# One core, a delta-rule attention feeding two token mixers: block transposes on VectorE in place of a second solve on TensorE

## The chip, the cores and the metric

One core of one Trainium2 chip runs the whole program. The metric is the device time of one execution in microseconds (us). The engines are named as the profile names them: PE is TensorE's matmul stream and PEld its weight loads, DVE is VectorE, ACT is ScalarE, POOL is GpSimd, SP is the queue that issues the DMAs. Each engine works through its own list of instructions in order and waits on semaphores.

## What is computed

The reference first runs a sequential delta rule, for 4 x 8 heads, 768 steps and a head size of 48:

```python
k_n = k / (np.linalg.norm(k, axis=-1, keepdims=True) + 1e-06)
for t in range(S):
    kt, vt, bt = (k_n[:, :, t], v[:, :, t], beta[:, :, t, None])
    y[:, :, t] = np.einsum('bhd,bhde->bhe', q[:, :, t], state)
    v_old = np.einsum('bhde,bhd->bhe', state, kt)
    state = state + bt[:, :, :, None] * np.einsum('bhd,bhe->bhde', kt, vt - v_old)
```

Its output, as `x` of shape 4 x 768 x 384, then goes through two dense blocks: a gated unit with a 768 x 768 spatial mix (`h = relu(x @ w_in)`, layer norm of one half, `u * v_s`, `@ w_out`), and a phase mix (`theta = x @ w_theta`, cosine and sine, two 768 x 768 token mixes, and `u + relu(u @ w_ch)`).

## The kernel before

The steps are taken in chunks of 64. A **unit** `u` is one chunk of two batches with all 8 heads: 24 units, `pair_of(u) = u % 2` and `chunk_of(u) = u // 2`. A tile is 128 partitions (two batches of 64 rows) by 8 heads times 64 columns, so 128 x 512. Within a unit the recurrence is a triangular system. Its inverse is built by doubling: `LEVELS = [2, 4, 8, 16, 32]`. Two forms of it are kept in float16, `z` and its transpose `t`. At a level `l`, PE makes `n * t` for every head (`level_w`, 8 matmuls with 128 x 128 weights), DVE masks it twice, once for each half of the partitions, into the block-diagonal `w[l]`, and PE then makes from `w[l]` both the new part of `t` (`level_t`, one matmul of 256 columns that brings the old `t` in through the identity, and 16 small ones of 64 x 64) and the new part of `z` (`level_z`, 8 matmuls). ACT copies the new part of `t` from PSUM (`turn`), DVE adds the new part of `z` to the old (`level_z`, one instruction with an operand in PSUM); at the last level ACT does it (`last_z`).

Around the inverse stand: `keys`, `key_betas`, `key_rests`, `beta_rests` on POOL (the normed keys, high halves and rests); `flip` on PE and `key_T` on ACT (their transposes); `query` on ACT (high half of q, scaled by 16) and on DVE (its rest, one `scalar_tensor_tensor` from float32); `products` on PE and `mask` on DVE (key by key and key by query); `n_highs`, `n_diags`, `a_highs` on ACT and `n_rests`, `a_rests` on POOL; `first_t` (PE transposes the first `z`); `newton`, a correction of the inverse (PE: 1 + 8 + 16 matmuls, DVE adds the identity to the PSUM result while it copies it); `z_rests`, `old_keys`, `r_full`, `solve`, `u_highs`, `u_rests`, `old_outputs`, `outputs`, `y_copy`, `y_full`, `state`, `s_full`, which form the right-hand side, solve it, make the outputs and bring the state on; and `turn_x`, `x_copy`, which hand the output to the dense part.

The work is a software pipeline written out by hand. A **body** `j` of the loop holds steps of several units: with `x = j`, the units `x`, `y = j - 1`, `n = j - 2`, `v = j - 3`, and ahead of it `f = j + 1`, `g = j + 2`, `k = j + 3`. Unit `x` runs levels 0 and 1, `y` levels 2 and 3, `n` level 4, the correction and the solve. Each engine's function (`sync`, `gpsimd`, `scalar`, `vector`, `tensor`) lists the steps of a body in an order of its own; what ties the engines together is semaphores alone. All of it is unrolled. SP's loads of k, q and v stand in one queue and wait for `k_read`, `q_rest` and `r_ready`, the signals that their buffers (two of each) are free. The norms of all keys are made in the first bodies (`norm_squares`, `norm_roots` on ACT, `norm_sums`, `norms` on DVE). The dense part follows at about 391 us of the profile (PE's `values` begins a little earlier, between the last units).

Of the kernel before, what the change touches and what calls it, by code (L numbers as in the profile page):

```python
# [152 lines left out]
def attention(nc, ctx, whole, q_dram, k_dram, v_dram, beta_dram, win_dram, xT, norm_keys, norm_small, win_raw, win, xs):  # L153
# [61 lines left out]
    q_high, q_rest = m.sem("q_high"), m.sem("q_rest")  # L215
# [68 lines left out]
    bodies = range(-4, NU + 3)  # L284

    def sync(sp):
# [3 lines left out]

        norm_load(0)
        sp.dma_start(beta, beta_dram).then_inc(beta_in, 16)
        for j in bodies:
            u = j + 4
            if live(u):
                need(sp, k_read, u - 1)
                sp.dma_start(kf[u % 2][:].rearrange("p h d -> p (h d)"), k_dram[u]).then_inc(k_in[u % 2], 16)
            u = j + 3
            if live(u):
                need(sp, q_rest, u - 1)  # L300
                sp.dma_start(qf[u % 2][:].rearrange("p n c -> p (n c)"), q_dram[u]).then_inc(q_in[u % 2], 16)
            if j == -4:
                norm_load(1)
            if j == -3:
                norm_load(2)
                sp.wait_ge(consts_half, 1)
# [4 lines left out]
            if j == -2:  # L311
                for g in range(5, len(GROUPS)):
                    norm_load(g)
            u = j + 1
            if live(u):
                need(sp, r_ready, u - 1)
                sp.dma_start(vf[u % 2][:].rearrange("p h d -> p (h d)"), v_dram[u]).then_inc(v_in[u % 2], 16)
            if j == WIN_BODY - 4:
                sp.wait_ge(summed, len(GROUPS))
                sp.dma_start(win_raw[:, LO, :].rearrange("p (k n) -> p k n", n=DF),  # L320
                             win_dram.rearrange("(k p) n -> p k n", p=P)).then_inc(win_in, 16)

    def gpsimd(pool):
# [94 lines left out]
        def key_betas(u):  # L418
            pool.wait_ge(kn_made, u + 1)
            tt(kb[:], kn[:], scale(beta_up, u), ALU.mult).then_inc(kb_made, 1)  # L420

        def beta_rests(u):
# [3 lines left out]
            tt(b_of[:, 1], kb[:], b_of[:, 0], ALU.subtract).then_inc(kb_rest, 1)  # L426

# [10 lines left out]
        for j in bodies:  # L438
            x, f, g, k, o = j, j + 1, j + 2, j + 3, j - 4
            if live(g):  # L440
                key_betas(g)
            if live(x):
                n_rests(x)
            if live(g):
                beta_rests(g)
# [4 lines left out]
            if live(x):  # L450
                a_rests(x)
            if live(k):
                key_rests(k)
            if k == 0:
                more_constants()
            if live(g):
                z_even(g)
            if live(o) and pair_of(o) == 0:
                x0_rests(o)
            if 0 <= j - WIN_BODY - 1 < 2 * KX:  # L460
                win_rests(j - WIN_BODY - 1)

    def scalar(act, values):
# [40 lines left out]
        def first_t(u):  # L504
            act.wait_ge(t_prod[u % 2], turns_of(u, -1))
# [60 lines left out]
        for j in bodies:  # L566
            x, y, n, v, f, g = j, j - 1, j - 2, j - 3, j + 1, j + 2
            if live(n):
                z_rests(n)
            if live(v) and updates(v):  # L570
                s_highs(v)
# [5 lines left out]
            if live(x):  # L577
                a_highs(x)
                turn(x, 0)
            if live(g):  # L580
                query(g)
            if g == 0:
                norm_squares(1)
            if g == 2:
                norm_squares(7)
            if live(y):
                turn(y, 3)
            if f == 0:
                norm_squares(3)
# [1203 lines left out]
```

## Time and profile before

| what | value |
|---|---|
| time, median of 3 runs | 886.49 us (885.16 to 887.18) |
| span of the profiled execution | 889.1 us |
| granted PE clock, mean | 0.981 of full |
| instructions | 31663 |
| PE matmuls | 13800 |
| busy share of the span: PE, DVE, ACT, POOL | 93%, 65%, 49%, 35% |

The profile is of one execution of its own; its span from the first to the last instruction stands beside the median of the three timed runs, which is 2.6 us less. No other time of the profiled execution is given. Shares of the span mix two stages: the attention, from about 16 to 391 us, which is many short instructions on four engines, and the dense part, which is long matmuls. Matmuls overlap one another in the pipeline, so their mean duration is not what one costs; the chain of work shows what a group of them adds.

### The profile page before, as it was taken

To read this page: it belongs to the slowest core of one execution; us is meant where nothing else is said; L and a number is where in the kernel's file an instruction comes from. 1 tells how busy PE (TensorE), PEld (TensorE's weight loads), DVE (VectorE), ACT (ScalarE), POOL (GpSimd) and SP (SyncE) were. 2 spreads that over 40 slices of the span, in tenths; PEclk is the share of its full clock that TensorE was granted. 3 is DMA by queue.
4 is the path that set the end of the run, shared out by engine and by line. 5 is a ranking of instruction groups with operands and counts; after the bars stand their busy time and mean duration, and the time that the engine had idled before them with its cause. 6 is when DMAs were issued, how large, how long until landed. Compare 5 with 4: busy or idle time off the path is not lost.

```text
span 889.1 us, 31663 instructions
## 1 busy us (share of the span) xinstructions
PE 827.0 (93%) x13800; PEld 771.4 (87%) x13800; DVE 578.7 (65%) x1116; ACT 438.0 (49%) x833; POOL 311.2 (35%) x366
## 2 busy tenths in 40 slices
PE   2788988998999898899999999999999999999998
PEld 1677877877878787679999999999999999999997
DVE  6897978898878788657616426346465835646534
ACT  5776767776767666447124124234344433334221
POOL 7785757786748472204100000000012121121220
PEclk9999999999989899899999999999999999999999
DMA  8122111111111200301000000001410100100101
GB/s 298 55 62 105 50 47 45 52 53 44 51 46 34 63 25 22 119 5 52 2 0 1 1 1 0 0 1 63 168 37 0 55 1 1 53 0 0 54 1 54
DMA packets 21681, 38.25 MB, mean 43 GB/s; under 512 B 1841, under 2 KB 15665, under 8 KB 21553
## 3 DMA queue, kind: packets, MB, share of 16 engines
q1 hardware_dynamic: 21552, 36.35, 12.5%
q8 instruction: 104, 1.70, 0.8%
q14 instruction: 25, 0.20, 0.1%
HBM read 31.56 MB, written 4.72 MB: 41 GB/s over the span
## 4 chain that ended last, share of the span: by engine, by line
PE 81%; DVE 6%; issue 6%; ACT 3%; POOL 2%; DMA 1%; SPq 0%; POOLq 0%; DVEq 0%; ACTq 0%
PE dense_ps L1105 16%; PE dense_ps L1107 16%; PE dense_ps L1106 16%; PE t_ps L876 4%; PE front_ps L840 4%; PE z_ps L885 4%; PE t_ps L863 3%; PE side_ps L943 2%; PE front_ps L827 2%; PE side_ps L985 2%; PE t_ps L872 1%; PE extra_ps L997 1%; PE side_ps L968 1%; PE t_ps L852 1%; DVE w_more L678 1%
## 5 line engine op out<-in xcount | busy, mean ns | idle before, releaser
L1307 POOL TENSOR_TENSOR vn_f<-vn_f 128x384 f32<-128x384 f32 x24 | 24.5, 1023 | 393.6 <-ACT vn_f L1352 393.6
L1105 PE MATMUL dense_ps<-w_spatial_pair,vn_pair 128*128 128x384 f32 x336 | 112.2, 334 | 0.0
L1106 PE MATMUL dense_ps<-w_spatial_pair,vn_pair 128*128 128x384 f32 x336 | 112.2, 334 | 0.0
L1107 PE MATMUL dense_ps<-w_spatial_pair,vn_pair 128*128 128x384 f32 x336 | 112.2, 334 | 0.0
L678 DVE TENSOR_TENSOR w_more<-t_ps,ident_band_lower 64x256 f16<-64x256 f32 x192 | 80.2, 418 | 20.9 <-PE t_ps L863 18.0
L465 ACT ACTIVATE t<-t_ps 128x512 f16<-128x512 f16 (+1 forms) x144 | 59.9, 417 | 35.4 <-PE t_ps L876 32.8
L1548 DVE TENSOR_TENSOR vn_pair<-vn_f,vn_pair 128x384 fp32r<-128x384 f32 x48 | 31.6, 661 | 58.7 <-ACT vn_pair L1314 58.7
L1105 PEld LDWEIGHTS dense_ps<-w_spatial_pair,vn_pair 128*128 128x128 f32 x336 | 63.1, 188 | 0.0
L1106 PEld LDWEIGHTS dense_ps<-w_spatial_pair,vn_pair 128*128 128x128 f32 x336 | 63.1, 188 | 0.0
L1107 PEld LDWEIGHTS dense_ps<-w_spatial_pair,vn_pair 128*128 128x128 f32 x336 | 63.1, 188 | 0.0
L1484 DVE BATCH_NORM_STATS2 stats<-v_u_f 128x6 f32<-128x512 f32 x24 | 16.6, 694 | 62.6 <-ACT v_u_f L1372 62.4
L388 POOL TENSOR_TENSOR z<-n_high,ident_band_lower 128x256 f16<-128x256 f16 x24 | 16.2, 674 | 109.4 <-ACT n_high L465 109.4
L1105 PE MATMUL dense_ps<-w_in_pair,x_pair 128*128 128x512 f32 (+1 forms) x144 | 54.1, 376 | 0.0
L863 PE MATMUL t_ps<-t,n_diag 128*128 128x64 f16 x960 | 51.0, 198 | 3.2 <-issue 1.8
L1314 ACT ACTIVATE g_pair<-v_u_f 128x384 fp32r<-128x384 f32 x32 | 16.8, 525 | 74.0 <-DVE v_u_f L1521 74.0
L1107 PE MATMUL dense_ps<-w_in_pair,x_pair 128*128 128x512 f32 (+1 forms) x144 | 52.4, 364 | 0.0
L1106 PE MATMUL dense_ps<-w_in_pair,x_pair 128*128 128x512 f32 (+1 forms) x144 | 52.2, 363 | 0.0
L1352 ACT ACTIVATE vn_f<-vn_f,quarter 128x384 f32<-128x384 f32 x24 | 14.8, 617 | 70.7 <-DVE vn_f L1542 70.7
L876 PEld LDWEIGHTS t_ps<-w_more,z 64*64 64x64 f16 x1536 | 33.4, 112 | 16.9 <-issue 5.4
L876 PE MATMUL t_ps<-w_more,z 64*64 64x64 f16 x1536 | 44.7, 199 | 2.1 <-issue 2.1
L863 PEld LDWEIGHTS t_ps<-t,n_diag 128*128 128x128 f16 x960 | 39.8, 102 | 6.0 <-issue 3.3
L683 DVE TENSOR_TENSOR z<-z_ps,z 128x256 f16<-128x256 f32 x96 | 40.0, 416 | 3.0 <-PE z_ps L885 2.0
(228 smaller groups left out, 2648.4 us busy)
## 6 DMA issues: line engine op xcount, KB each, us to landing
qT_in<-in_q SPq DMA_DIRECT2D x24, 256.0 KB, 4.0
k_in<-in_k SPq DMA_DIRECT2D x24, 192.0 KB, 3.2
v_in<-in_v SPq DMA_DIRECT2D x24, 192.0 KB, 2.4
outT<-g_f SPq DMA_DIRECT2D x6, 576.0 KB, 3.2
w_spatial_f<-in_w_spT SPq DMA_DIRECT2D x3, 768.0 KB, 7.1
w_in_f<-in_k SPq DMA_DIRECT2D x3, 576.0 KB, 6.8
x_f<-in_k SPq DMA_DIRECT2D x3, 576.0 KB, 8.9
w_in_f<-in_w_in SPq DMA_DIRECT2D x1, 1536.0 KB, 8.0
```

The lines of the kernel that those rows point to most:

```text
L465: return nc.scalar.activation(out, in_, ACT.Copy, scale=scale)
L678: tt(to, odd_even(whole_(ta[u % 2]), l)[r:r + C, :, :, 0, :], keep[r:r + C], ALU.mult).then_inc(w_ready[u % 2], 1)
L683: tt(to, odd_even(whole_(za[u % 2]), l)[:, :, :, 1, :], to, ALU.add).then_inc(z_ready[u % 2], 1)
L840: last = mm(front[r:r + C, n * P:n * P + P], kbT[d, b, n, r:r + C], kq[u % KQ][d, o, n, :, r:r + C], start=e == 0, stop=e == 2)
L863: last = mm(ta[u % 2][:, h * C:h * C + C], nd[u % NS_][:, h, :], t[u % TS][:, h, :], start=True, stop=True)
L876: last = mm(tile(ta[u % 2], r, h), z[u % ZS][r:r + C, h, :], w[l][r:r + C, h, r:r + C], start=False, stop=True, skip_group_check=True)
L885: last = mm(za[u % 2][:, h * C:h * C + C], w[l][:, h, :], z[u % ZS][:, h, :], start=l < NL - 1, stop=True, skip_group_check=True)
L1105: mm(out, lhs(LO), rhs(HI), start=first, stop=False)
L1106: mm(out, lhs(HI), rhs(LO), start=False, stop=False)
L1107: return mm(out, lhs(HI), rhs(HI), start=False, stop=last)
L1307: tt(ta[:, r], ta[:, r], xt[:, r], ALU.mult).then_inc(zr_full, 1)
L1548: tt(zs[:, LO, r, n], a[:, r], zs[:, HI, r, n].bitcast(F32), ALU.subtract).then_inc(z_rest, 1)
```

## The change

1. At levels 0 to 3 PE no longer makes `t`. Once `z` has its new part, DVE transposes it in 32 x 32 blocks into `t` (`nc.vector.transpose`, 128 x 512 float16, SBUF to SBUF). PE makes `t` at the last level alone (`last_t`).
2. `z`'s old part is now brought in by PE at every level (one matmul with the identity, 256 columns), and ACT copies the new `z` at levels 0 to 3 (`level_z` on ACT) in place of `turn`; DVE's `level_z` is gone.
3. The rest of the query moves to POOL (`tt` of two tiles), for which ACT scales q in place (a new copy of 128 x 512 float32).
4. The correction's identity is added by PE (a matmul of 512 columns), and ACT copies the result; DVE's `newton` is gone.
5. The order of every engine's body is new: the pipeline starts a body earlier (`range(-5, NU + 3)`), the query is handled two bodies earlier (`i = j + 4`), `products(g, 1)` one body earlier, `a_highs` one earlier, `x_copy` one later; `level_w(x, 2)` and `level_z(y, 4)` now end a body on PE; `key_betas` and `beta_rests` are done with `keys`; SP issues v, k, q in this order; the steps of the norms lie elsewhere in the first bodies.

```diff
@@ sync @@
+        def k_load(u):
+            need(sp, k_read, u - 1)
+        def q_load(u):
+            need(sp, q_rest, u - 1)
+        def v_load(u):
+            need(sp, r_ready, u - 1)
         for j in bodies:
+            p, x = j + 5, j
+            if live(x): v_load(x)
+            if live(p): k_load(p)
...
+            if live(p): q_load(p)
@@ gpsimd @@
+        def query(u):
+            pool.wait_ge(q_high, u + 1)
+            pool.wait_ge(q_scaled, u + 1)
+            tt(kq[u % KQ][:, 1, :, 1, :], qf[u % 2][:], kq[u % KQ][:, 0, :, 1, :], ALU.subtract).then_inc(q_rest, 1)
+            order: z_even(f) a_rests(x) x0_rests(o) n_rests(x) z_odd(f) keys(k) key_betas(k) key_rests(k) beta_rests(k) query(k)
@@ scalar @@
             copy(kq[u % KQ][:, 0, :, 1, :], qf[u % 2][:], UP).then_inc(q_high, 1)
+            copy(qf[u % 2][:], qf[u % 2][:], UP).then_inc(q_scaled, 1)
-        def turn(u, l):
-            act.wait_ge(t_prod[u % 2], turns_of(u, l))
-            copy(even(t[u % TS], l), odd_even(whole_(ta[u % 2]), l)[:, :, :, 0, :]).then_inc(t_ready[u % 2], 1)
+        def level_z(u, l):
+            act.wait_ge(z_prod[u % 2], levels_of(u, l))
+            copy(odd(z[u % ZS], l), odd_even(whole_(za[u % 2]), l)[:, :, :, 1, :]).then_inc(z_ready[u % 2], 1)
+        def newton(u):
+            act.wait_ge(new_prod, u + 1)
+            copy(t[u % TS][:], whole_(extra)).then_inc(new_ready, 1)
+            order: x_copy(v) last_t(n) last_z(n) level_z(y,2) newton(n) first_t(x) r_highs(n) z_rests(n) n_highs(f)
+                   key_T(g,1) u_highs(n) level_z(x,0) level_z(y,3) s_highs(v) key_T(g,0) y_copy(n) level_z(x,1)
+                   n_diags(f,C) n_diags(f,0) a_highs(f) query(i)
@@ vector @@
-        def query(u): (one scalar_tensor_tensor)
-        def level_z(u, l):
-            tt(to, odd_even(whole_(za[u % 2]), l)[:, :, :, 1, :], to, ALU.add).then_inc(z_ready[u % 2], 1)
-        def newton(u):
-            tt(t[u % TS][:], cast(ident, H), whole_(extra), ALU.add).then_inc(new_ready, 1)
+        def level_t(u, l):
+            dve.wait_ge(z_ready[u % 2], adds_of(u, l))
+            nc.vector.transpose(t[u % TS][:].rearrange("p h c -> p (h c)"), z[u % ZS][:].rearrange("p h c -> p (h c)"))\
+                .then_inc(t_ready[u % 2], 1)
+            order: level_w(y,2)x2 mask(f,1) r_full(n) r_second(n) level_t(y,2) mask(f,0) r_rests(n) level_w(x,0)
+                   level_w(y,3) level_w(x,0) level_w(y,3) u_rests(n) level_t(x,0) level_t(y,3) level_w(x,1)x2
+                   s_rests(v) y_full(n) level_w(y,4) level_t(x,1) level_w(y,4) s_full(n)
@@ tensor @@
-        def level_t(u, l):
+        def last_t(u):
+            l = NL - 1
         def level_z(u, l):
-            if l == NL - 1:
-                mm(half_of(za[u % 2], l, 1), identh[:], half_of(z[u % ZS][:].rearrange("p h c -> p (h c)"), l, 1),
-                   start=True, stop=False, skip_group_check=True)
+            pe.wait_ge(w_ready[u % 2], 2 * levels_of(u, l))
+            mm(half_of(za[u % 2], l, 1), identh[:], half_of(z[u % ZS][:].rearrange("p h c -> p (h c)"), l, 1),
+               start=True, stop=False, skip_group_check=True)
         def newton(u):
+            mm(extra[:], identh[:], cast(ident, H), start=False, stop=False, skip_group_check=True)
+            order: last_t(n) old_keys(n) level_z(y,2) newton(n) first_t(x) products(f,0) z_rests(n) level_w(x,0)
+                   level_w(y,3) flip(g,1) solve(n) level_z(x,0) level_z(y,3) flip(g,0) old_outputs(n) level_w(x,1)
+                   outputs(n) level_w(y,4) level_z(x,1) products(g,1) state(n) turn_x(n) level_w(x,2) level_z(y,4)
```

## Rows read from the trace of the kernel before

**Rows 1.** The view of the cores: span and mean granted PE clock.
```profile
core 0: 889.1 us, clock 0.981
```

**Rows 2.** Busy time by stretch; the columns stand in the first row.
```profile
core 0: us, PE busy (x) PEld busy (x) DVE busy (x) ACT busy (x) POOL busy (x), PEclk, DMA share, GB/s
90.00:360.00 270.00, 245.45 (x8404) 215.23 (x8404) 227.23 (x470) 186.18 (x376) 178.77 (x208) 0.96 0.15 44
...
410.00:889.00 479.00, 474.31 (x2726) 465.60 (x2724) 251.32 (x447) 167.59 (x306) 53.70 (x50) 1.00 0.06 23
```

**Rows 3.** One step of each unit's state: count, duration min/median/max ns, first and last start.
```profile
L722 DVE SCALAR_TENSOR_TENSOR state<-side_ps,state x22: 556/557/558, 59.9 to 375.6; 128x384 f32<-128x384 f32 x22
```

**Rows 4.** The chain of work from 90 to 360 us, by line.
```profile
by line: PE t_ps L876 10.8%; issue 10.0%; PE z_ps L885 9.7%; PE front_ps L840 9.4%; PE t_ps L863 8.3%; PE front_ps L827 6.1%; PE side_ps L943 5.6%; PE side_ps L985 4.1%; PE t_ps L872 3.6%; PE extra_ps L997 3.2%; PE side_ps L968 2.8%; PE t_p
```

**Rows 5.** The chain's pieces in order of time, 211 to 250 us: start us, us, what.
```profile
211.75 0.32 PE extra_ps L895
212.07 0.23 PE extra_ps L898 x8
212.31 0.37 PE extra_ps L902 x16
...
244.87 0.11 PE t_ps L872
244.98 0.37 PE t_ps L876 x16
245.35 0.69 PE side_ps L943 x44
...
246.28 1.55 issue
```

**Rows 6.** DVE groups of both stages: busy us, mean ns of one | idle before.
```profile
L683 DVE TENSOR_TENSOR z<-z_ps,z 128x256 f16<-128x256 f32 x96 | 40.0, 416 | 3.0 <-PE z_ps L885 2.0
L657 DVE SCALAR_TENSOR_TENSOR kq<-qT_in,kq 128x512 f16<-128x512 f32 x16 | 16.4, 1022 | 2.4 <-ACT kq L465 2.3
L687 DVE TENSOR_TENSOR t<-ident_band_lower,extra_ps 128x512 f16<-128x512 f16 x24 | 16.3, 681 | 1.3 <-PE extra_ps L902 1.2
```

**Rows 7.** DVE lines by themselves: durations min/median/max in ns.
```profile
L657 DVE SCALAR_TENSOR_TENSOR kq<-qT_in,kq x16: 693/950/1401, 11.5 to 316.8; 128x512 f16<-128x512 f32 x16
L657 DVE SCALAR_TENSOR_TENSOR kq_more<-qT_in,kq_more x8: 681/806/1217, 60.4 to 346.0; 128x512 f16<-128x512 f32 x8
L706 DVE TENSOR_TENSOR rl_pair<-rf,rl_pair x24: 558/688/1599, 51.6 to 391.2; 128x384 f16<-128x384 f32 x24
L668 DVE TENSOR_TENSOR na<-front_ps,mask x48: 678/690/693, 18.8 to 354.4; 128x512 f32<-128x512 f32 x48
```

**Rows 8.** ACT groups from 90 to 360 us.
```profile
L465 ACT ACTIVATE t<-t_ps 128x256 f16<-128x256 f32 x90 | 34.2, 380 | 20.9 <-PE t_ps L876 20.8
L465 ACT ACTIVATE z_rest<-extra_ps 128x512 f16<-128x512 f32 x18 | 10.7, 597 | 7.6 <-PE extra_ps L911 7.5
L465 ACT ACTIVATE z<-z_ps 128x256 f16<-128x256 f32 x18 | 7.0, 389 | 0.5 <-PE z_ps L885 0.5
L465 ACT ACTIVATE kq<-qT_in 128x512 f16<-128x512 f32 x11 | 6.9, 630 | 0.0
```

**Rows 9.** A POOL group of the same shape as the moved rest, and POOL's longest wait (90 to 360 us).
```profile
L366 POOL TENSOR_TENSOR n_rest<-na,n_high 128x512 f16<-128x512 f32 x24 | 28.4, 1184 | 0.0
...
POOL z L388 <- ACT n_high L465: 89.8, 18, 10.1
```

**Rows 10.** Stretches at the low clock, same columns as Rows 2.
```profile
204.50:208.00 3.50, 3.50 (x69) 3.08 (x66) 1.71 (x5) 1.46 (x3) 2.97 (x5) 0.51 0.02 5
221.60:225.00 3.40, 3.40 (x69) 3.08 (x67) 2.27 (x5) 2.24 (x4) 3.40 (x5) 0.50 0.02 5
248.90:255.80 6.90, 6.90 (x165) 6.31 (x164) 3.94 (x10) 3.42 (x6) 5.12 (x7) 0.51 0.02 6
```

**Rows 11.** The first units on POOL, in order of time: start us, us.
```profile
23.33 0.73 POOL L390 TENSOR_TENSOR z<-z,ident_band_lower 128x256 f16<-128x256 f16 x1
34.22 1.06 POOL L390 TENSOR_TENSOR z<-z,ident_band_lower 128x256 f16<-128x256 f16 x1
45.19 0.73 POOL L390 TENSOR_TENSOR z<-z,ident_band_lower 128x256 f16<-128x256 f16 x1
57.35 0.74 POOL L390 TENSOR_TENSOR z<-z,ident_band_lower 128x256 f16<-128x256 f16 x1
```

**Rows 12.** The page's DMA issues: count, KB each, median us from issue to landing.
```profile
qT_in<-in_q SPq DMA_DIRECT2D x24, 256.0 KB, 4.0
k_in<-in_k SPq DMA_DIRECT2D x24, 192.0 KB, 3.2
```

More of the change, by code:

```diff
@@ L282, in adds_of @@
         return (u // 2) * (NL - 1) + l + 1
-    bodies = range(-4, NU + 3)
+    bodies = range(-5, NU + 3)
     def sync(sp):
@@ L455, in gpsimd @@
                 more_constants()
[L456 to L459, printed above, removed]
+            if live(k):
+                beta_rests(k)
+                query(k)
             if 0 <= j - WIN_BODY - 1 < 2 * KX:
@@ L566, in scalar @@
         for j in bodies:
-            x, y, n, v, f, g = j, j - 1, j - 2, j - 3, j + 1, j + 2
+            i, g, f, x, y, n, v = j + 4, j + 2, j + 1, j, j - 1, j - 2, j - 3
+            if live(v):
+                x_copy(v)
             if live(n):
-                z_rests(n)
-            if live(v) and updates(v):
-                s_highs(v)
+                last_t(n)
+                last_z(n)
+            if live(y):
+                level_z(y, 2)
+            if live(n):
+                newton(n)
+            if live(x):
+                first_t(x)
+            if live(n):
+                r_highs(n)
+                z_rests(n)
+            if live(f):
+                n_highs(f)
+            if live(g):
+                key_T(g, 1)
+            if g == 0:
+                norm_roots(1)
             if live(n):
@@ L754, in vector @@
                 level_w(y, 2, C)
-            if live(n):
-                r_full(n)
-            if live(y):
-                level_z(y, 1)
-            if live(n) and carries(n):
-                r_second(n)
-            if live(n):
-                newton(n)
-            if live(x):
-                level_w(x, 0, 0)
-                level_w(x, 0, C)
-            if x == 1:
-                norms(2, (0, 1))
-            if live(n):
-                r_rests(n)
             if live(f):
@@ L799, in vector @@
             if live(y):
+                level_w(y, 4, 0)
+            if live(x):
+                level_t(x, 1)
+            if x == 0:
+                norm_sums(6)
+            if live(y):
                 level_w(y, 4, C)
-                level_z(y, 3)
-                level_w(y, 4, 0)
+            if y == 0:
+                norms(2, (2, 3, 4))
             if live(n) and updates(n):
                 s_full(n)
-            if f == 0:
-                norm_sums(2)
-                norm_sums(3)
-            if live(g) and g > 0:
-                query(g)
-            if f == 1:
-                norm_sums(6)
-                norm_sums(7)
     def tensor(pe, values):
@@ L1001, in tensor @@
         for j in bodies:
-            x, y, n, f, g = j, j - 1, j - 2, j + 1, j + 2
-            if live(y):
-                level_w(y, 2)
+            g, f, x, y, n = j + 2, j + 1, j, j - 1, j - 2
             if live(n):
-                level_t(n, 4)
+                last_t(n)
             if live(n) and carries(n):
                 old_keys(n)
+            if live(y):
+                level_z(y, 2)
+            if live(n):
+                newton(n)
+            if n == NU - 1:
+                values(1)
             if live(x):
                 first_t(x)
+            if live(f):
+                products(f, 0)
             if live(n):
-                newton(n)
-                level_z(n, 4)
+                z_rests(n)
             if n == NU - 1:
@@ L1039, in tensor @@
             if live(y):
-                level_t(y, 3)
+                level_z(y, 3)
+            if live(g):
+                flip(g, 0)
             if live(n) and carries(n):
@@ L1046, in tensor @@
                 outputs(n)
[L1047 removed]
+            if live(n) and n >= NU - 2:
                 values(n - NU + 3)
[L1049 to L1052 removed]
             if live(y):
@@ L1055, in tensor @@
             if live(x):
-                level_t(x, 1)
+                level_z(x, 1)
+            if live(g):
+                products(g, 1)
             if live(n) and updates(n):
```

208 lines of the change are left out of this document (91 added, 117 removed).

## The prediction, made before the changed kernel was run

> **What bounds the kernel now.** I read the profile from the coarse to the fine: the cores, the busy time by stretch, one instruction that comes once a unit, the chain of work, then the groups of instructions on each engine.
>
> The core's span is 889.1 us at a mean clock of 0.981 [rows 1]. The three timed runs have a median of 886.49 us; I sum changes against the profiled execution and take them off the median. The stretches show two stages [rows 2]. From 410 us on PE is busy 474.3 of 479 us on long matmuls; no line of the diff runs there, so I carry this stage over unchanged. Before it lies the attention. The state's last sum comes once a unit, 22 times between 59.9 and 375.6 us [rows 3], so a unit takes 315.7 / 21 = 15.03 us. That is the number that the change can move, and it counts 21 times.
>
> In the 270 us from 90 to 360 the engines are busy: PE 245.5, DVE 227.2, ACT 186.2, POOL 178.8 [rows 2]. Per unit (times 15.03 / 270) that is DVE 12.65, ACT 10.36, POOL 9.95. PE's figure is swollen by overlapping matmuls, so for PE I read the chain of work [rows 4]: its leading lines are all PE's, and 10.0% is "issue", time in which PE waited for nothing that the profile shows. In order of time [rows 5] this is a stop of a microsecond or more in the midst of a group, such as the 1.55 us at 246.28. So 1.5 us a unit are stops, and most of the rest is PE going from one group to the next. PE bounds the attention; DVE, 84% busy (12.65 / 15.03), is the next, with 2.38 us idle a unit. ACT and POOL have 4.7 and 5.1 us.
>
> **The change, part by part, per unit.**
>
> PE loses `level_t` at four levels. The 16 small matmuls (L876) hold the chain 0.37 us [rows 5], so 4 x 0.37 = 1.48 us go. The identity matmul of 256 columns (L872, 0.11 us) is not saved: at the same four levels `z` now wants one. The correction gets a matmul of 512 columns, 0.32 us by its neighbour L895 [rows 5]. PE: -1.48 + 0.32 = -1.16 us. Of the 466 matmuls of a unit 403 remain (4 x 17 less, 5 more), 13.5% fewer; the stops come in the midst of groups, so I take them as in proportion to the instructions: 13.5% of 1.5 is -0.20 us. The bounds are nothing and half of the stops, 0.75.
>
> DVE loses `level_z` four times at 0.416, `newton` at 0.68 and `query` at 0.95 (16 at 1.022 and 8 at about 0.81) [rows 6, 7], together 3.29. It gains four transposes of 128 x 512 float16. No row shows one. From below: 0.42, the time of DVE's 256-column additions, if two elements went at a time. From above: 1.02, the mean of the float32 query rest on the same 128 x 512, which is 0.68 when undisturbed and up to 1.40 when not [rows 6, 7]. Nearest is 0.68: a DVE instruction over 512 columns takes that whether its inputs are float32 from PSUM (L668, 678 to 693 ns) or a float16 result is written (L687, 681) [rows 6, 7]. 4 x 0.68 = 2.72, so DVE goes to 12.65 - 3.29 + 2.72 = 12.08 us.
>
> The Trainium skill ("VectorE: DVE Perf Modes", section "The three transpose paths") gives 311 ns for a 128 x 128 bf16 block transpose on VectorE. An estimate from that page for 512 columns at its 0.96 GHz is 0.71 us, and four would be 2.84. No row here shows a transpose.
>
> What stretches the query rest from 0.68 to 1.40 and `r_rests` (L706) from 0.56 to 1.60, while `mask` (L668) never exceeds 0.693 [rows 7]? The first two read both operands from SBUF, the mask one from PSUM and one from SBUF. So I expect a transpose, with one operand, to behave like the mask. The Trainium skill ("SBUF — State Buffer", section "Who interferes with whom") has it that a DVE instruction with two SBUF inputs contends with a GpSimd instruction that reads SBUF. The trace agrees in that 0.56 becomes 1.60. The rule speaks against giving POOL another reader; it would leave the transposes alone.
>
> ACT: four copies of `z` at 0.389 for four of `t` at 0.380 (+0.04), the correction's copy as z_rest's 0.597, the in-place scaling of q as the 0.630 of the other copy of q [rows 8]: +1.27, to 11.6 us. POOL gains the query rest, 1.18 us as `n_rests` of the same shape [rows 9], to 11.1 us. POOL waits 89.8 us in 18 units for `n_highs` [rows 9], 5 us each, and the rest of the query is read by `products` a body later, so it is hidden in that wait. Without that cover it would cost its 1.18 us. ACT's work is hidden by its 4.7 us idle, but some of it now stands ahead of copies for which PE waits.
>
> A level's path gets longer: mask, PE, ACT, PE before; now mask, PE, ACT, a 0.68 us transpose on DVE, PE. One unit has two levels in a body: two w groups and two z groups at about 0.3 to 0.45, four masks at 0.42, two copies at 0.39 and two transposes come to 5.4 us, well inside a body of 14, as another unit's work stands between. What can be late is `level_w` behind a transpose that DVE has not reached, since DVE's list is fuller for its length (12.08 of 13.9 is 87%, ACT 83% after 69%, POOL 80% after 66%). I charge 0.25 us a unit for this; the bounds are 0 and the whole gain on PE, 1.16.
>
> SP: q is loaded two bodies ahead, behind `query` on POOL of the unit before last at the end of a body; its reader on ACT stands at the end of the next. 4.0 us of transfer [rows 12] are hidden by a body. The k load is asked for at a body's start as before. In v's case the wait is for the same `r_full` as before. I cost all of this at nothing; were q late, `query` on ACT would hold up `x_copy` of the next body, by at most the 4.0 us in the first units.
>
> The start: the first units come 10.9, 11.0 and 12.2 us apart on POOL [rows 11], faster than the steady pace, and POOL is nearly full there. Its 1.18 us more for each of the first units, and part of it hidden, I put at +2 us in all (bounds 0 and 3.5, three units). The tail and the first dense values are as before.
>
> **Sum.** A unit: -1.16 - 0.20 + 0.25 = -1.11, so 13.92 us. 21 x -1.11 = -23.3, +2 for the start: -21.3. 886.5 - 21.3 = 865 us. DVE would then idle 1.84 us a unit in place of 2.38. With the bounds of one transpose at 0.42, or of stops at nothing, the forecast's own range is 855 to 876.
>
> **The rivals.**
>
> *More than the sum.* PE's stops fall by half (0.75) and nothing is late: 15.03 - 1.16 - 0.75 = 13.12 us, 21 x -1.91 + 2 = -38: 848 us. For it: the stops are in the midst of dense groups. Against it: DVE at 12.08 would have to run at 92%. Chance 0.12.
>
> *DVE becomes the bound (the other side).* Transposes cost 1.02 us. DVE is then 13.44 us; with the same idle of 1.84, a unit takes 15.28 us: 21 x 0.25 + 2 = +7: 894 us. It decides from the price at which 9.36 + 4T + 1.84 reaches 15.03 less a tenth for the start, T = 0.93 us. For it: instructions with SBUF operands do stretch [rows 7], and POOL is to read more of the time. Against it: the one-operand reasoning above. Chance 0.18.
>
> *The order jams.* Everything is at 80% or more and each engine works in order; three quarters of the gain are lost to late hops, 0.3 us a unit remains: 21 x -0.3 + 2 = -4: 882 us. It would show as waits of PE on DVE's transposes or ACT's copies. Against it: PE waits little on others now. Chance 0.10.
>
> *The clock eats it.* The granted clock was 0.50 or 0.51, the lower level of 1.2 GHz, in stretches such as 204.5 to 208.0 and 248.9 to 255.8 us [rows 10]; the latter follows the 1.55 us stop of [rows 5]. A mean of 0.981 means 34 us at half rate, some 17 us of PE's work. With less to do PE stands still more often; twice as many stretches would cost another 17 us: 865 + 17 = 882 us. Chance 0.08.
>
> *Nothing measurable*, gains and lateness cancelling within 0.2% (1.8 us, about what a measurement of this kernel can tell): 0.06.
>
> **How the numbers follow.** The forecast has 0.46, and with 0.12, 0.10 and 0.08 of the other cases that end below 884.7 us, faster has 0.76. Same has 0.06, slower 0.18. The likeliest case gives 865 us. The range must leave out at most 2 in 10: from 848, the faster rival, to 888, which takes in the two small gains, no change, and the cheap edge of the slower rival.
>
> **What would show it.** Right: no L876-like group outside the last level; a transpose at 0.65 to 0.72 us with min and max close together; the state's instruction every 13.9 us; "issue" in the chain near 1.3 us a unit; DVE busy about 12.1, ACT 11.6, POOL 11.1 us a unit; `r_rests` stretched as before. Wrong: transposes of 0.93 us or more, or of spread durations; PE's waits on DVE's transposes above 0.5 us a unit; first units further apart than 12.5 us; more than 34 us at the low clock. The single number that can break the forecast is the transpose's; next the lateness, for which only bounds are known.

## The result, and the profile of the changed kernel

The changed kernel takes 865.34 us (median of 4 runs, 863.79 to 866.04), the kernel before 885.83 us on the same chip: the ratio is 0.9754, with a 95% interval of 0.9720 to 0.9787. The forecast was 865 us. The number was met, but two of its terms were not: the units gained more than forecast and the start lost more, and the two misses nearly cancel.

The cores' view, then the busy time by stretch, as [rows 1] and [rows 2] of before:

```profile
core 0: 863.0 us, clock 0.992
```

```profile
core 0: us, PE busy (x) PEld busy (x) DVE busy (x) ACT busy (x) POOL busy (x), PEclk, DMA share, GB/s
45.00:60.00 15.00, 11.40 (x163) 8.95 (x159) 12.37 (x24) 7.77 (x16) 10.76 (x13) 0.76 0.15 44
...
66.60:345.00 278.40, 256.59 (x8314) 219.20 (x8312) 257.48 (x502) 228.57 (x471) 215.98 (x251) 1.00 0.19 55
...
85.00:340.00 255.00, 236.87 (x7699) 202.33 (x7696) 237.80 (x463) 210.02 (x433) 201.21 (x234) 1.00 0.17 47
```

The profiled execution itself took 864.72 us, its span is 863.0. DVE is busy 237.8 of 255 us, 93%, where it had 84% [rows 2]; and the granted clock is 1.00 over the whole steady part, where it was 0.96. The low level of 1.2 GHz shows in one place, around 45 to 66 us: the mean is 0.76 from 45 to 60 us and 0.50 from 60 to 66.6.

The state's last sum, once a unit, as [rows 3]:

```profile
L737 DVE SCALAR_TENSOR_TENSOR state<-side_ps,state x22: 557/558/558, 72.3 to 350.2; 128x384 f32<-128x384 f32 x22
```

This row and [rows 3] split the difference of the spans, 889.1 - 863.0 = 26.1 us, without remainder. The first sum comes 72.3 - 59.9 = 12.4 us later. The 21 units take 277.9 us in place of 315.7, 13.23 each in place of 15.03: 37.8 us less. From the last sum to the end it is 512.8 us after 513.5. So 12.4 - 37.8 - 0.7 = -26.1. The medians differ by 20.5 us, 5.6 us less: before's span lies above the times of its timed runs and after's below. A second trace of the changed kernel, on another chip, has its first sum at 70.5 us and 13.34 us a unit, so differences of 0.1 us a unit, or of 2 us at the start, can't be told between single traces.

The chain of work from 85 to 340 us, as [rows 4]; PE held nearly all the leading places there, DVE holds them now:

```profile
by line: DVE w_more L697 18.3%; issue 14.1%; DVE t L701 12.5%; DVE state_pair L742 8.3%; DVE state L733 4.2%; ACT t L481 4.1%; DVE yf L746 3.7%; DVE ul_pair L726 3.3%; ACT ul_pair L481 2.9%; PE extra_ps L916 2.8%; ACT n_high L481 2.8%; PE z
```

What PE waited for from 90 to 340 us: engine and line, releaser, us in total, times, longest. First before, then after:

```profile
PE side_ps L943 <- issue: 4.3, 4, 1.6
PE front_ps L840 <- issue: 3.3, 4, 1.5
PE side_ps L971 <- issue: 2.3, 2, 1.2
...
PE side_ps L943 <- DVE rl_pair L706: 1.3, 3, 0.5
```

```profile
PE side_ps L966 <- DVE yf L746: 8.1, 16, 0.7
PE side_ps L942 <- DVE state L737: 3.5, 19, 0.2
PE z_ps L898 <- issue: 0.6, 1, 0.6
PE side_ps L982 <- issue: 0.5, 1, 0.5
```

All rows of this view with "issue" add up to 19.5 us in 25 stops before, and to 1.5 us in 4 stops after (5.4 us in 13 stops in the second trace of the changed kernel). In their place PE waits 12.5 us for other engines, where it had waited 1.3. The 14.1% of "issue" in the chain above are therefore for the most part not PE's: they lie between steps of DVE and ACT.

The traces show what ends PE's stops. Instructions arrive by DMA on queue q8, in packets of 16 KB (the page's line: packets, MB, share; before, then after):

```profile
q8 instruction: 104, 1.70, 0.8%
```

```profile
q8 instruction: 92, 1.51, 0.7%
```

That most of these are PE's is inferred: their number falls from 104 to 92 as PE's matmuls and weight loads do, from 27,600 to 24,576. From 90 to 340 us of the kernel before one comes every 3.95 us in the median, and each of the 25 stops ends 1.2 to 1.6 us after one has landed. The same holds for every stop from 90 to 340 us in all traces of this study: 143 stops, 1.1 to 1.7 us. So I read a stop as PE standing without its next instructions. What makes a packet late shows on SP. In the kernel before the load of v waits for `r_full`, and k and q stand behind it, so 640 KB set out within 1 us; a stop of PE follows:

```profile
139.06 0.33 SPq L317 DMA_DIRECT2D v_in<-in_v  x1
139.43 0.43 SPq L297 DMA_DIRECT2D k_in<-in_k  x1
139.91 0.43 SPq L301 DMA_DIRECT2D qT_in<-in_q  x1
...
143.65 0.21 PE L943 MATMUL side_ps<-rl_pair,z_rest 64*64 64x48 f16 x1 [1.06 <-issue]
```

The packet that ended this stop landed at 142.2 us, and the data loads moved from 140.0 to 143.8. In the kernel before 18 of 62 packets had more than 60 KB of data loads beside them (from 1.5 us ahead of their start to their landing), and 17 of these 18 were followed by a stop, of the other 44 only 8. In the changed kernel the three loads set out one by one:

```profile
134.36 0.33 SPq L293 DMA_DIRECT2D k_in<-in_k  x1
139.30 0.33 SPq L297 DMA_DIRECT2D qT_in<-in_q  x1
142.15 0.33 SPq L301 DMA_DIRECT2D v_in<-in_v  x1
```

There 34 of 60 packets have such company, 192 or 256 KB at a time, and 2 are followed by a stop. This is read from the traces; no run moved SP's loads alone.

DVE's lines by themselves, min/median/max in ns, as [rows 7]. The last fence is `s_rests` in the kernel before:

```profile
L701 DVE STREAM_TRANSPOSE t<-z x96: 668/701/714, 35.9 to 357.6; 128x512 f16<-128x512 f16 x96
...
L742 DVE TENSOR_TENSOR state_pair<-state,state_pair x22: 517/1260/1276, 81.9 to 358.2; 128x384 f16<-128x384 f32 x22
...
L721 DVE TENSOR_TENSOR rl_pair<-rf,rl_pair x24: 549/551/559, 63.2 to 365.3; 128x384 f16<-128x384 f32 x24
```

```profile
L727 DVE TENSOR_TENSOR state_pair<-state,state_pair x22: 546/548/550, 68.7 to 383.5; 128x384 f16<-128x384 f32 x22
```

A transpose costs 0.70 us and varies by 0.05. `s_rests`, which had never been stretched, takes 1.26 us in the median (1.11 in the mean from 85 to 340 us); `r_rests`, the stretched one of [rows 7], takes 0.55. Both read two operands from SBUF. In order of time (start us, us) `s_rests` lies on two of GpSimd's instructions:

```profile
148.44 1.27 DVE L742 TENSOR_TENSOR state_pair<-state,state_pair 128x384 f16<-128x384 f32 x1
...
148.38 0.92 POOL L420 TENSOR_TENSOR kn_pair<-kn,kn_pair 128x384 f16<-128x384 f32 x1
149.25 1.15 POOL L425 TENSOR_TENSOR kb_pair<-kn,beta_up 128x384 f16<-128x384 f32 x1
```

The start, on POOL, as [rows 11], and ScalarE's wait for the load of q:

```profile
25.72 0.73 POOL L399 TENSOR_TENSOR z<-z,ident_band_lower 128x256 f16<-128x256 f16 x1
35.96 0.73 POOL L399 TENSOR_TENSOR z<-z,ident_band_lower 128x256 f16<-128x256 f16 x1
48.34 0.73 POOL L399 TENSOR_TENSOR z<-z,ident_band_lower 128x256 f16<-128x256 f16 x1
65.01 0.73 POOL L399 TENSOR_TENSOR z<-z,ident_band_lower 128x256 f16<-128x256 f16 x1
...
22.17 0.63 ACT L481 ACTIVATE kq<-qT_in 128x512 f16<-128x512 f32 x1 [2.85 <-DMA qT_in<-in_q]
```

The first of GpSimd's rows comes 2.4 us later than in [rows 11], and from the first to the fourth it takes 39.3 us in place of 34.0.

### The profile page after: what moved, and what is told of

It reads as the page before. It is cut to its first block, busy times and chain, and to the rows that moved or that the text cites. A ratio compares the mean times of both kernels' runs of the same rounds, so it can differ in the third digit from the quotient of the medians.

```text
span 863.0 us, 28592 instructions
## 1 busy us (share of the span) xinstructions
PE 803.3 (93%) x12288; PEld 744.7 (86%) x12288; DVE 573.1 (66%) x1068; ACT 458.8 (53%) x881; POOL 330.7 (38%) x390
## 4 chain that ended last, share of the span: by engine, by line
PE 61%; DVE 21%; ACT 7%; issue 7%; POOL 2%; DMA 1%; DVEq 0%; ACTq 0%; POOLq 0%
PE dense_ps L1114 17%; PE dense_ps L1116 17%; PE dense_ps L1115 17%; DVE w_more L697 6%; DVE t L701 5%; DVE state_pair L742 3%; ACT t L481 1%; DVE state L733 1%; DVE yf L746 1%; DVE ul_pair L726 1%; ACT ul_pair L481 1%; PE extra_ps L916 1%; PE front_ps L854 1%; PE z_ps L895 1%; PE z_ps L898 1%
## 5 line engine op out<-in xcount | busy, mean ns | idle before, releaser
L701 DVE STREAM_TRANSPOSE t<-z 128x512 f16<-128x512 f16 x96 | 64.9, 694 | 4.9 <-ACT z L481 4.9
L481 ACT ACTIVATE z<-z_ps 128x256 f16<-128x256 f32 x120 | 44.8, 381 | 28.5 <-PE z_ps L898 28.0
L877 PE MATMUL t_ps<-t,n_diag 128*128 128x64 f16 x960 | 46.2, 197 | 2.7 <-DVE t L701 1.5
L687 DVE TENSOR_TENSOR na<-front_ps,mask 128x512 f32<-128x512 f32 x48 | 33.1, 690 | 19.9 <-PE front_ps L854 19.2
L895 PE MATMUL z_ps<-z,identh 128*128 128x256 f16 x120 | 34.8, 290 | 11.3 <-DVE w_more L697 6.8
L877 PEld LDWEIGHTS t_ps<-t,n_diag 128*128 128x128 f16 x960 | 35.7, 100 | 9.4 <-DVE t L701 2.9
L1323 ACT ACTIVATE vn_pair<-vn_f 128x384 fp32r<-128x384 f32 x48 | 25.1, 525 | 28.7 <-POOL vn_f L1316 19.2
```

The costliest lines, as they stand in the source:

```text
L481: return nc.scalar.activation(out, in_, ACT.Copy, scale=scale)
L687: tt(na[u % 2][:, HP * i:HP * i + HP].rearrange("p n a c -> p n (a c)"), front[:].rearrange("p (n c) -> p n c", n=HP), cast(masks[:].rearr ...
L701: nc.vector.transpose(t[u % TS][:].rearrange("p h c -> p (h c)"), z[u % ZS][:].rearrange("p h c -> p (h c)"))\
L877: last = mm(ta[u % 2][:, h * C:h * C + C], nd[u % NS_][:, h, :], t[u % TS][:, h, :], start=True, stop=True)
L895: mm(half_of(za[u % 2], l, 1), identh[:], half_of(z[u % ZS][:].rearrange("p h c -> p (h c)"), l, 1), start=True, stop=False, skip_group_ch ...
L1323: return nc.scalar.activation(out, in_, ACT.Copy)
```

## The experiments

Each group (the old order; one engine's work; the start) ran on a chip of its own, beside the kernel before. The kernel before took 891.6 us in the first group, 891.7 in the second and 893.5 in the third, so results are compared by their ratio to it, and inside a unit by the pace: (last start - first start) / 21 of the state's last sum. The changed kernel's own ratio was 0.9754 on its first chip and 0.9697 on that of the third group; it did not run in the second.

### The parts in the old order

Four kernels keep the order of before. Three take one part each, the fourth all three. The rule for placing: a new step stands where its forerunner stood; PE's `level_z` stands where `level_t` stood, and DVE's transpose directly ahead of the masks that follow it.

```diff
 (DVE, transposes)
-                level_w(y, 3, 0)
-                level_z(y, 2)
-                level_w(y, 3, C)
+                level_t(y, 2)
+                level_w(y, 3, 0)
+                level_w(y, 3, C)
 (identity: PE and ACT)
+            mm(extra[:], identh[:], cast(ident, H), start=False, stop=False, skip_group_check=True)
+                newton(y)
                 last_z(y)
 (query: at the end of GpSimd's body)
                 z_even(g)
+                query(g)
```

**Transposes alone.** 

> The old order and only the first part of the change: block transposes on VectorE, the old z brought in by TensorE, ScalarE copying the new z; correction and query rest as before. Each step stands where its forerunner stood. TensorE has 1.48 us a unit less, VectorE 4 x 0.70 - 4 x 0.416 = 1.14 us more (13.8 of a unit of 15.0). Theory A, TensorE's work and stops set the pace in both kernels and the order matters little: about 13.6 us a unit, some 30 us faster than before. Theory B, as soon as TensorE is relieved VectorE's length sets the pace: at its 93% busy of the changed kernel 13.8 us of work need 14.8 us, 5 us faster. Theory C, in the old order the longer path of a level (mask, TensorE, ScalarE, transpose) makes engines wait for each other: slower than before by 10 us or more.

Measured: 1037.5 us, ratio 1.164 (1.155 to 1.173), the pace 20.99 us. That is theory C, and far beyond its 10 us. From 100 to 360 us PE waits 55.7 us for the transposes, in 49 stops.

**Identity alone.** 

> The old order and only the correction's identity on TensorE (one matmul of 512 columns more, 0.2 to 0.3 us a unit) with ScalarE's copy (0.60 more) and VectorE relieved of 0.68 us. Theory A (TensorE sets the pace of the old kernel): 4 to 7 us slower. Theory B (VectorE already counts there): 0 to 10 us faster.

Measured: 892.5 us, ratio 1.0028 (0.9991 to 1.0066), the pace 15.04 us. No difference can be told; theory A's 4 us and no change both lie in the interval, 5 us or more of gain does not.

**Query rest alone.** 

> The old order and only the query rest on GpSimd (1.15 us a unit more), with ScalarE's second copy (0.61 more) and VectorE relieved of 0.95 us. Theory A: within 3 us of before. Theory B: 5 to 15 us faster.

Measured: 898.7 us, ratio 1.0102 (1.0046 to 1.0157). Theory A had it within 3 us and theory B faster; it is slower. The state's sum shows where it is:

```profile
L724 DVE SCALAR_TENSOR_TENSOR state<-side_ps,state x22: 557/558/559, 68.0 to 382.1; 128x384 f32<-128x384 f32 x22
```

The pace is 14.96 us against 15.03, no more apart than two traces of one kernel; the first sum comes 8.1 us later. In the first units PE's products wait for GpSimd's new instruction (waits from 20 to 70 us; then the first units on POOL):

```profile
PE front_ps L839 <- POOL kq L431: 4.7, 3, 2.0
```

```profile
25.48 0.73 POOL L390 TENSOR_TENSOR z<-z,ident_band_lower 128x256 f16<-128x256 f16 x1
38.08 0.73 POOL L390 TENSOR_TENSOR z<-z,ident_band_lower 128x256 f16<-128x256 f16 x1
52.40 0.73 POOL L390 TENSOR_TENSOR z<-z,ident_band_lower 128x256 f16<-128x256 f16 x1
```

12.6 and 14.3 us apart in place of 10.9 and 11.0.

**All three.** 

> The old order and all three parts: the same instructions as the changed kernel in another order, so it prices the order. VectorE 12.4 us of work a unit as in the changed kernel, TensorE the same. If the order is worth nothing: 865 us. Theory C, the order is what makes the gain: 885 us or more. My guess is 875 to 885.

Measured: 988.8 us, ratio 1.109 (1.103 to 1.116), worse than any guess. It is 97 us slower than before, where the changed kernel, with the same instructions in another order, is 20 us faster. The busy time from 100 to 360 us, the waits there, and the state's sum:

```profile
100.00:360.00 260.00, 206.17 (x5584) 176.48 (x5582) 172.38 (x332) 158.02 (x318) 146.90 (x176) 0.81 0.13 38
```

```profile
PE t_ps L864 <- DVE t L693: 51.5, 55, 2.3
...
DVE w_more L689 <- PE t_ps L864: 32.1, 55, 0.7
```

```profile
L729 DVE SCALAR_TENSOR_TENSOR state<-side_ps,state x22: 557/557/558, 79.3 to 470.9; 128x384 f32<-128x384 f32 x22
```

The pace is 18.65 us, yet DVE is busy only 66%. With a transpose directly ahead of its own masks, DVE sends `t` to PE and stands, 0.6 us on average (32.1 / 55), until PE's `level_w` is there, 55 times in this stretch; PE in turn stands for DVE, and the granted clock is 0.81. In the changed kernel other work stands between a transpose and the next masks of the same unit. This is one placement in the old order and not the best one: it shows what an order can cost, and the new order is worth at most this difference. PE's own stops are gone here as well (0.3 us in one stop from 90 to 340 us), with the old order: PE goes through 43 matmuls and weight loads a us where it went through 63, and a packet of instructions is wanted every 5.9 us.

### The new order, with one engine's work changed

```diff
 (new_half_t: 256 of the 512 columns)
-nc.vector.transpose(t[u % TS][:].rearrange(...), z[u % ZS][:].rearrange(...))
+nc.vector.transpose(t[u % TS][:, 0:HP].rearrange(...), z[u % ZS][:, 0:HP].rearrange(...))
 (new_more_t: a spare one ahead of it; a_high and a_rest have four buffers in place of five)
+nc.vector.transpose(spare[turn_of[0] % 4][:].rearrange(...), z[u % ZS][:, 0:HP].rearrange(...))
 (new_pe_back: in level_z, levels 0 to 3)
+                for h in range(H):
+                    for r in SIDES:
+                        mm(tile(ta[u % 2], r, h), z[u % ZS][r:r + C, h, :], w[l][r:r + C, h, r:r + C],
+                           start=True, stop=True, skip_group_check=True)
```

**Half transposes.** 

> The changed kernel with each block transpose on VectorE made over 256 of its 512 columns (the other heads' t is left as it was, so that part of the computation is left out). Theory V, VectorE sets the steady pace of the changed kernel: a transpose costs some 0.27 us less, 4 x 0.27 = 1.07 us a unit, and the unit falls from 13.2 to about 12.2 us: 20 to 25 us faster than the changed kernel, near 842 us. Theory P, TensorE and the ring of waits between the engines set it: within 5 us of 865.

**More transpose.** 

> The changed kernel with one more block transpose of 256 columns into a spare tile ahead of each of the four, so that a transpose costs about 1.1 us: the price of the prediction's slower rival, whose limit was 0.93. Theory V: 4 x 0.4 = 1.6 us a unit, the unit at 14.8 us, 30 to 36 us slower than the changed kernel, near 898 us and slower than the kernel before. Theory P: 10 us at most.

**TensorE's matmuls given back.** 

> The changed kernel with the 16 small matmuls given back to TensorE at four levels (64 a unit, their result in t's bank is never read), 4 x 0.37 = 1.48 us of TensorE a unit. Theory V: TensorE has slack, 0 to 10 us slower than the changed kernel. Theory P: 21 x 1.48, some 30 us slower. I also look whether TensorE's stops in the midst of groups and the stretches at the low clock, gone in the changed kernel's steady part, come back with the instructions.

| kernel | ratio to before (95%) | first to last state sum | pace, us a unit |
|---|---|---|---|
| half transposes | 0.9629 (0.9571 to 0.9688) | 69.7 to 345.4 | 13.13 |
| changed kernel | 0.9754 (0.9720 to 0.9787) | 72.3 to 350.2 | 13.23 |
| more transpose | 0.9856 (0.9796 to 0.9916) | 73.0 to 361.9 | 13.76 |
| matmuls given back | 1.0156 (1.0090 to 1.0222) | 76.3 to 389.7 | 14.92 |

Neither theory holds alone. 1.07 us of DVE's work taken away speeds a unit by 0.10 us, no more than the changed kernel's two traces differ: nothing can be told. The spare transposes, 4 x 0.43 = 1.7 us, slow it by 0.53. 64 matmuls given back to PE slow it by 1.69, 26 ns each, slightly more than the 0.37 / 16 = 23 ns of [rows 5]: of the 1.80 us a unit that the whole change gained, nearly all goes with them. By this PE has no slack even where DVE is 93% busy and leads the chain, and with DVE relieved I take it that PE holds the pace at about 13.1. One rival stays open: the matmuls given back stand ahead of products that ACT waits for, so they also lengthen the path from engine to engine. The busy time of the two transpose kernels from 100 to 330 us:

```profile
100.00:330.00 230.00, 214.23 (x7039) 184.63 (x7034) 198.73 (x420) 191.71 (x393) 183.70 (x214) 1.00 0.17 48
```

```profile
100.00:330.00 230.00, 211.06 (x6735) 176.22 (x6733) 217.70 (x468) 185.88 (x382) 182.39 (x213) 1.00 0.18 48
```

In the second, DVE has 217.7 / 230 x 13.76 = 13.02 us of work a unit and stands 0.74. The changed kernel has 12.36 in this stretch (214.8 / 230 x 13.23), so the 1.7 us of spare transposes came to 0.66 of more work, and the pace rose by 0.53, most of that. One reason is that the rest of the state gave up its stretching, 0.61 us in the median after 1.26:

```profile
L745 DVE TENSOR_TENSOR state_pair<-state,state_pair x22: 517/613/1083, 83.1 to 369.6; 128x384 f16<-128x384 f32 x22
```

DVE stands 0.87 us a unit in the changed kernel and 0.74 here, so its limit is near too; my estimate from these two is 0.1 us away from PE's. I had written that DVE would keep 1.84 us idle, and from that took 0.93 us as the price of a transpose at which the change stops paying. At about 1.1 us (0.43 + 0.67) it still pays.

PE's stops do not follow the number of its instructions alone: with 64 matmuls a unit given back they add up to 5.3 us in 11 stops from 90 to 340 us, as many as in the second trace of the changed kernel (5.4 in 13), against 19.5 us before, although PE then issues one matmul a unit more than before and as many instructions a us (64 after 63). What this kernel shares with the changed one is SP's order, with the three loads apart; the two of the old order whose PE work is as before have SP's burst, and 19.4 us (identity) and 22.2 us (query rest) of stops. Nor does the clock follow the number: it is 1.00 in the stretch from 100 to 330 us of this kernel too. With few stops and the full clock it still takes 14.92 us a unit, only 0.11 less than before.

**The rest of the state earlier.**

```diff
 (DVE)                                    (ACT)
                 r_rests(n)                               r_highs(n)
+            if live(v) and updates(v):   +            if live(v) and updates(v):
+                s_rests(v)               +                s_highs(v)
                                                          z_rests(n)
```

> The changed kernel with the rest of the state (two operands from SBUF, 1.26 us in the median where it was 0.55 before, as GpSimd is reading beside it) moved behind r_rests on VectorE, where GpSimd waits for n_highs, and its high half on ScalarE ahead of z_rests. Theory V and the collision: it costs 0.55 us again, 0.6 to 0.7 us a unit less: 12 to 15 us faster than the changed kernel. If the collision only moves to another instruction, no change; if the moved steps are late for the solve, up to 10 us slower.

Measured: 863.3 us, ratio 0.9681 (0.9621 to 0.9740), whose interval overlaps the changed kernel's. The pace is 13.18 us (71.4 to 348.1), no difference that can be told. I expected 12 to 15 us of gain from DVE's shorter list. `s_rests` did go back to 0.55 us, and DVE has 11.85 us of work a unit (229.4 / 255 x 13.18); the pace stays, as with the half transposes.

### The start

```diff
 (q ahead)
-kf, qf = copies("k_in", 2, [P, H, D]), copies("qT_in", 2, [P, HP, P])
+kf, qf = copies("k_in", 2, [P, H, D]), copies("qT_in", 3, [P, HP, P])
-            need(sp, q_rest, u - 1)
+            need(sp, q_rest, u - 2)
+            if live(p): q_load(p)        # now ahead of norm_load(5..7)
 (start: the above, and on DVE)
-            if x == 0: norm_sums(3)
-            if x == 0: norm_sums(4)
+            if f == 0: norm_sums(3); norm_sums(4)    # at the end of the body before
 (all three varied kernels: a_high and a_rest have four buffers in place of five)
```

**Base.** 

> The changed kernel once more, beside the three that vary its start and on their chip, as their base. Between 862 and 872 us; the unit's pace 13.2 us, the first state sum at about 72 us again, with a stretch at the low clock before it.

**q ahead.** 

> The changed kernel with three buffers for q in place of two (and four in place of five for a_high and a_rest, which no instruction waits for), and the load of q for unit 2 ahead of the last norm loads. Theory Q: in the first units ScalarE stood 2.85 us before the query of unit 2 because its load waited for the query rest on GpSimd; without that wait the first state sum comes 2 to 3 us earlier and the whole by as much. Theory L: other work (norm sums on VectorE between the levels, GpSimd's fuller list, the low clock) is late in any case and nothing is gained, below 1 us.

**q ahead and sums early.** 

> As the kernel with q ahead, and two of the norm sums (1.3 us each on VectorE) moved out of the body of the first unit's levels into the one before, where VectorE stands idle for 5 us. Theory L: 2.6 us more than the former kernel gains, the first state sum at 67 to 68 us. If GpSimd's list is what paces the first units: no more than the former.

**Both, and the early rest of the state.** 

> Both changes of the start and the early rest of the state together: the unit at 13.15 us (TensorE sets it, so the rest of the state gives only 0.05 to 0.1 us a unit), and 5 us at the start: 5 to 8 us faster than the changed kernel on the same chip.

| kernel | us | ratio to before (95%) | first to last state sum |
|---|---|---|---|
| changed kernel again | 866.56 | 0.9697 (0.9651 to 0.9742) | 70.5 to 350.6 |
| q ahead | 865.73 | 0.9695 (0.9652 to 0.9738) | 72.0 to 350.0 |
| q ahead, sums early | 864.65 | 0.9679 (0.9635 to 0.9722) | 68.9 to 347.1 |
| all three | 861.21 | 0.9643 (0.9600 to 0.9685) | 69.6 to 345.1 |

The wait for q goes, and the first `n_highs` comes 1.4 us earlier (23.31 against 24.67 us), but 0.8 us of median is all that follows: theory L. The sums give another 1.1 us of median, where theory L had 2.6, and the first sum comes at 68.9 us, where it had 67 to 68. Neither of these steps is clear of noise. All three together are: the runs lie at 859.75 to 862.61 us, those of the changed kernel on the same chip at 863.65 to 868.69, and no two overlap. I had expected 5 us of that from the start and little from the pace; the traces have it the other way round, 0.9 us at the first sum (69.6 after 70.5) and 4.6 us over the 21 units (13.12 after 13.34 us), with the spread of single traces on both. The profile shows `s_rests` back at its short form and DVE at 229.0 of 255 us:

```profile
L743 DVE TENSOR_TENSOR state_pair<-state,state_pair x22: 545/551/552, 74.7 to 350.2; 128x384 f16<-128x384 f32 x22
```

```profile
85.00:340.00 255.00, 234.55 (x7760) 201.02 (x7757) 229.00 (x466) 211.42 (x435) 193.66 (x231) 1.00 0.17 49
```

This is the fastest kernel of the third group, 5.35 us below the changed one.

## Why the prediction was right, and where it was not

The forecast's form held: TensorE bounded the kernel before, the change took work off it, and the gain is made 21 times. That its total came out is luck. Point by point:

- **PE's work, -1.16 us a unit.** Borne out at its price: 64 of the small matmuls cost 1.69 us when given back, 1.48 was charged. The identity's +0.32 is not told apart by its run, which was level with before.
- **The transpose, 0.68 us.** Measured 0.70, from 0.668 to 0.714, undisturbed. Its nearest row was the right one. The Trainium skill's figure ("VectorE: DVE Perf Modes", section "The three transpose paths"), from which I had estimated 0.71 us, agrees with the 0.70 of this trace.
- **DVE 12.08, ACT 11.6, POOL 11.1 us a unit.** Measured (busy share of 255 us times 13.23): 12.34, 10.90, 10.44. DVE is above because the rest of the state became 0.5 us dearer, by the means, and `r_rests` 0.23 cheaper. Why ACT and POOL are 0.7 us below was not looked into. I had said that `r_rests` would stay stretched: the collision moved to the other instruction with two SBUF operands. The Trainium skill ("SBUF — State Buffer", section "Who interferes with whom") says that a DVE instruction with two SBUF inputs contends with a GpSimd instruction that reads SBUF. This trace agrees: `s_rests` beside GpSimd's reads takes 1.26 us where it took 0.55, and the transposes, with one operand, stay at 0.67 to 0.71.
- **The stops, -0.20 us a unit: this step failed.** They went from 19.5 to 1.5 us in 250 us, 1.17 to 0.08 a unit, beyond my bound of half. I took them as in proportion to PE's instructions, because they come in the midst of groups; the kernel with its matmuls given back has more instructions than before and 5.3 us of stops. The traces show that they end when a packet of instructions has landed, and that before 17 of the 25 follow a packet that lay beside SP's burst of three loads, which the new order of SP, costed at nothing, took apart. That SP's order is the cause is read, not tested. My 1.5 us a unit was also too large a start: it took all "issue" in the chain, 10.0%, as PE's, and PE's own stops were 1.17. The sign I had named, "issue" near 1.3 us a unit in the chain, did not come either: it is 14.1% of 13.23, or 1.87, mostly between steps of DVE and ACT.
- **The clock, left as it was in the sum, dearer in a rival: this had the wrong sign.** The steady part's mean rose from 0.95 (66.6 to 366 us) to 1.00. At 15.03 us a unit that is about 0.7 us. From 60 to 400 us of the kernel before there are seven low stretches, and each comes behind one of PE's longer stops, of 1.1 to 3.0 us (not every such stop has one behind it); with the stops they went. PE's waits for other engines from 90 to 340 us, 0.7 us at most, brought none.
- **The lateness, +0.25 us a unit.** -1.16, the stops' -1.1 and the clock's -0.7 would make -3.0 us; the unit gained 1.80. So about 1.2 us a unit, a remainder and no measured figure, came back; 0.6 of it shows as PE's waits for other engines (12.5 us in 250, after 1.3). The term had the right sign, a bound (1.16) near the truth, and a fifth of its size. With one placement in the old order the same instructions cost 3.6 us a unit more than before, the low clock included, so what I called lateness is the largest unknown in such a change, and I treated it as a small one.
- **The start, +2 us, bounds 0 and 3.5: this step failed.** It is +12.4 us, and +10.6 in the second trace of the changed kernel. The query rest on GpSimd costs 8.1 us there even in the old order. In the new order 2.4 us are lost before the first unit's second half (the load of q, costed at nothing, is waited for 2.85 us), and 5.3 us from the first to the fourth unit, where norm sums of 1.3 us stand between the levels and the clock's mean from 45 to 60 us is 0.76. The other 4.7 us lie between GpSimd's fourth `z_odd` and the first state sum: 7.3 us, after 2.5 before. Part of it is no loss of pace but a longer way through a body, since in the steady part that distance is 7.0 us, where it was 3.8 (after, then before):

```profile
158.64 0.73 POOL L399 TENSOR_TENSOR z<-z,ident_band_lower 128x256 f16<-128x256 f16 x1
...
165.62 0.56 DVE L737 SCALAR_TENSOR_TENSOR state<-side_ps,state 128x384 f32<-128x384 f32 x1
```

```profile
205.71 0.73 POOL L390 TENSOR_TENSOR z<-z,ident_band_lower 128x256 f16<-128x256 f16 x1
...
209.54 0.56 DVE L722 SCALAR_TENSOR_TENSOR state<-side_ps,state 128x384 f32<-128x384 f32 x1
```

  The runs took less than 2 us of this away (the first sum at 68.9 us after 70.5); the rest is told apart by reading alone.

So the unit's term was -1.11 and is -1.80, the start's +2 and is +12.4. In the steady part it was the faster rival (13.12 us a unit) that came true, at 13.23, and the total of 865 us was met by two errors of some 14 and 10 us that point opposite ways, and by the 5.6 us by which the medians differ less than the profiled spans. The slower rival's condition was not met, and its threshold was wrong: at 1.1 us a transpose the kernel was still faster than before, because DVE ran with 0.74 us idle a unit and not 1.84, and because its stretched instruction gave back a part of what the transposes took.

## What to carry to other kernels

Split a forecast of a pipelined kernel into start, pace times count, and tail, and read one instruction's first and last start in both traces: here one row showed that a total that was right had two wrong parts. When an engine stops with nothing to wait for, look whether its stops end with a packet of instructions, and what data loads lie beside it; the order of the queue that issues them belongs in the sum. When a chain across three engines gets longer, where its steps stand in each list can be worth several times the work moved: put other work between a step and the one that needs its echo. Trace the same kernel twice before reading anything into 0.1 us a unit. Look in the first units for what a rearrangement puts onto an engine that is full only there.

## What was not expected of the hardware

- `s_rests` goes from 0.55 to 1.26 us (128 x 384, two operands in SBUF) when it falls beside GpSimd's reads, and back to 0.55 when it is moved to where GpSimd waits; the block transpose of 128 x 512 float16 stays within 0.668 to 0.714 us in the same kernel, and takes 0.434 us in the median over 256 columns.
- PE's stops of 0.2 to 1.6 us in the midst of matmul groups end 1.2 to 1.6 us after a 16 KB packet of instructions has landed, 25 of 25 in the kernel before. 17 of them follow a packet that lay beside the 640 KB of the data loads.
- PE's granted clock: a mean of 0.71 from 100 to 360 us with transposes alone in the old order, 0.81 with all parts, 0.95 before, 1.00 in the changed kernel. The slow kernels wait and also run at the lower level for part of the time:

```profile
100.00:360.00 260.00, 203.32 (x4975) 175.11 (x4975) 175.60 (x323) 132.45 (x260) 125.45 (x147) 0.71 0.12 35
```
